# The last layer of a fused attention, router and expert kernel: unit banks, low parts and the order at the end

### Which function is being tuned?

```python
def _moe_ref(x, expert_emb, tau, w1, w2):          # N, D, E, F = 1536, 512, 8, 1024
    ...
    for e in range(E):
        mask = expert_idx == e
        ...
        h = np.maximum(x[mask] @ w1[e], 0.0)
        out[mask] = gate_w[mask, None] * (h @ w2[e])
    return out.astype(np.float32)

def _moe2_ref(x, w_in, w_out, a, b):               # w_in 512 x 2048, w_out 2048 x 512
    h = x @ w_in
    h2 = h * h
    h3 = h2 * h
    P = a[0] + a[1] * h + a[2] * h2 + a[3] * h3
    Q = 1.0 + np.abs(b[0]) * np.abs(h) + np.abs(b[1]) * h2
    g = P / (Q + 1e-06)
    return (g @ w_out).astype(np.float32)
```

### Which lines change?

In the last layer the hidden units go round three PSUM banks (0 to 2) where they had two, the denominators have one bank (4) where they had two, and the output banks are 6, 7, 3 and 5. TensorE waits for VectorE's cubic of step s - 3; ScalarE waits for the Newton step of s - 1 before it writes a denominator. Low parts 5 to 7 of w_in are made by VectorE ahead of the loop of steps, low parts 0 and 1 of w_out by GpSimd ahead of its first hidden low part. A weight slot is loaded again by halves: its w1 pieces once the hidden products of its expert are done, its w2 pieces once the second products are. The counts of the router are kept as 16-bit numbers, read without a mask. At the end TensorE, and VectorE in its two halves, go in another order.

```diff
@@ -26,6 +26,7 @@
 NLC = TOK // LC
 LT = LC // P
 STEPS = FF // P
+OWN_LOWS = (0, 1, 5, 6, 7)
 HW = D + E
 GCOL, TCOL = H * HW, H * HW + 1
 XW = H * HW + 2
...
@@ -91,7 +92,7 @@
         seen = nsq[:, 0:2]
         pos_i = sb("pos_i", [P, NT], I32)
         tok_sorted = sb("tok_sorted", [P, NT], I32)
-        table = sb("table", [1, 3, E], I32)
+        table = sb("table", [1, 3, E, 2], U16)
         ready_n = EQ[0:1, 3, 0:1].bitcast(I32)
 
         def weight_slot(n):
@@ -220,9 +221,8 @@
         def bounds(eng, e, rows=(0, 1, 2)):
 
             bottom, top = (0, 1, 0), (E + 5, E + 6, TOK)
-            loaded = [nc.values_load(table[0:1, r, bass.ds(e, 1)], engines=[eng.engine], min_val=bottom[r], max_val=top[r],
-                                     skip_runtime_bounds_check_because=WHY) for r in rows]
-            return [nc.s_assert_within(v & 4095, bottom[r], top[r], skip_runtime_bounds_check_because=WHY) for v, r in zip(loaded, rows)]
+            return [nc.values_load(table[0:1, r, bass.ds(e, 1), 0], engines=[eng.engine], min_val=bottom[r], max_val=top[r],
+                                   skip_runtime_bounds_check_because=WHY) for r in rows]
 
         def start_of(eng, i):
 
@@ -231,7 +231,7 @@
         def column(off, lo, i):
             return nc.s_assert_within(off + CH * i - CH * lo, 0, TOK, skip_runtime_bounds_check_because=WHY)
 
-        out_bank = tuple(PS[:, b, :] for b in (6, 7, 2, 3))
+        out_bank = tuple(PS[:, b, :] for b in (6, 7, 3, 5))
         GH, GL = (x[:, :, :].rearrange("p (g a) t -> p g (a t)", a=2) for x in (HH, HL))
 
         def own(x, c, k):
@@ -242,13 +242,13 @@
 
             if done:
                 return last_den[:, :]
-            return PS[:, 4 + s % 2, 0:LC // 2 if s == NLC * STEPS - 1 else LC]
+            return PS[:, 4, 0:LC // 2 if s == NLC * STEPS - 1 else LC]
 
         parts = (slice(0, LC // 2), slice(LC // 2, LC))
 
         def low_count(matrix, p):
 
-            order = (tuple((E, n) for n in range(5)) + ((E + 1, 0), (E + 1, 1), (E, 5), (E + 1, 2), (E, 6), (E + 1, 3), (E, 7), (E + 1, 4)))
+            order = tuple((E, n) for n in range(8)) + tuple((E + 1, n) for n in (2, 3, 4))
             return 8 * E + order.index((matrix, p)) + 1
 
         block = ctx.enter_context(nc.Block())
@@ -284,8 +284,11 @@
                     sp.dma_start(RAW[par][:, p, :].rearrange("p (f m) -> p f m", f=2),
                                  src[at:at + CH, :].rearrange("(f p) m -> p f m", p=P)).then_inc(raw_in[par][p // 2], 16)
 
-            def load_expert(e, par):
+            def load_expert(e, par, free=None):
                 load_columns(par, w1[bass.ds(e, 1)].rearrange("a r c -> (a r) c"), range(4))
+                if free is not None:
+
+                    sp.wait_ge(y_ps, 2 * free)
                 load_rows(par, w2[bass.ds(e, 1)].rearrange("a r c -> (a r) c"), range(4, 8), 4)
 
             load_head(1, 1)
@@ -344,7 +347,8 @@
             def used_up(e):
 
                 end, = bounds(sp, e, (1,))
-                sp.wait_ge(y_ps, 2 * end)
+                sp.wait_ge(h_ps, 4 * end)
+                return end
 
             sp.wait_ge(rows_known, 1)
             lo, hi = bounds(sp, 0, (0, 1))
@@ -356,19 +360,20 @@
                 for n in range(2):
                     lo, hi = bounds(sp, 2 * ep + n + 1, (0, 1))
                     second_chunk(lo)
-                    used_up(2 * ep + n)
-                    load_expert(2 * ep + n + 2, n)
+                    load_expert(2 * ep + n + 2, n, used_up(2 * ep + n))
                     more_chunks(lo, hi)
             lo, total = bounds(sp, E - 1, (0, 1))
             second_chunk(lo)
-            used_up(E - 2)
-            load_columns(0, w_in, range(8))
+            end = used_up(E - 2)
+            load_columns(0, w_in, range(4))
+            sp.wait_ge(y_ps, 2 * end)
+            load_columns(0, w_in, range(4, 8))
             more_chunks(lo, total)
 
 
-            sp.wait_ge(h_ps, 4 * total)
+            used_up(E - 1)
             load_rows(1, w_out, range(4), 0)
-            used_up(E - 1)
+            sp.wait_ge(y_ps, 2 * total)
             load_rows(1, w_out, range(4, 8), 0)
             sp.wait_ge(rows_sent, 32 * NT)
 
@@ -642,15 +647,15 @@
                     pe.wait_ge(yl_done, KD * c)
                 if start and j % 2 == 0:
                     pe.wait_ge(w_low, low_count(E, j // 2))
-                if needed(s - 1):
-
-                    pe.wait_ge(w_done, s - 1)
+                if needed(s - 2):
+
+                    pe.wait_ge(w_done, s - 2)
                 for k in range(KD):
                     if start and j == 0 and k % 2 == 0:
 
                         pe.wait_ge(first_low, k // 2 + 1)
                     m = slice(k * CH + (j % 2) * P, k * CH + (j % 2 + 1) * P)
-                    last = cut_products(PS[:, j % 2, :], HIGH[0][:, j // 2, m], LOW[0][:, j // 2, m], LX[(c + 1) % 2][:, k, :],
+                    last = cut_products(PS[:, s % 3, :], HIGH[0][:, j // 2, m], LOW[0][:, j // 2, m], LX[(c + 1) % 2][:, k, :],
                                         own(YL, c, k), k == 0, k == KD - 1)
                 last.then_inc(g3_done, 1)
 
@@ -667,10 +672,10 @@
             def second_product(c, j, start):
                 pe.wait_ge(gl_done, STEPS * c + j + 1)
                 if start and j % 2 == 0:
-                    if j < 10:
+                    if j // 2 in OWN_LOWS:
+                        pe.wait_ge(last_lows, OWN_LOWS.index(j // 2) + 1)
+                    else:
                         pe.wait_ge(w_low, low_count(E + 1, j // 2))
-                    else:
-                        pe.wait_ge(last_lows, j // 2 - 4)
                 for t in range(LT):
                     if j == 0 and c:
 
@@ -690,20 +695,18 @@
                     elif c:
                         second_product(c - 1, STEPS + j - LAG, c == 1)
 
-            for t in range(2):
-                for j in range(STEPS - LAG, STEPS - 1):
-                    pe.wait_ge(gl_done, STEPS * (NLC - 1) + j + 1)
-                    second_tile(NLC - 1, j, t)
-            second_tile(NLC - 1, STEPS - LAG, 2)
-            pe.wait_ge(end_lows, 1)
-            second_tile(NLC - 1, STEPS - 1, 0)
-            second_tile(NLC - 1, STEPS - 1, 1)
-            second_tile(NLC - 1, STEPS - LAG, 3)
-            second_tile(NLC - 1, STEPS - 2, 2)
-            pe.wait_ge(end_lows, 2)
-            second_tile(NLC - 1, STEPS - 1, 2)
-            second_tile(NLC - 1, STEPS - 2, 3)
-            second_tile(NLC - 1, STEPS - 1, 3).then_inc(g4_done, 1)
+            c = NLC - 1
+            pe.wait_ge(gl_done, NLC * STEPS - 2)
+            for t in range(LT):
+                second_tile(c, STEPS - 3, t)
+            pe.wait_ge(gl_done, NLC * STEPS - 1)
+            for n in range(2):
+                for t in (2 * n, 2 * n + 1):
+                    second_tile(c, STEPS - 2, t)
+                pe.wait_ge(end_lows, n + 1)
+                for t in (2 * n, 2 * n + 1):
+                    last = second_tile(c, STEPS - 1, t)
+            last.then_inc(g4_done, 1)
 
         @block.scalar
...
@@ -888,7 +891,7 @@
                 nc.scalar.activation(own(YT, c, t), out_bank[t], ACT.Copy).then_inc(o_act, 1)
 
             def magnitudes(s, cols=slice(0, LC)):
-                h = PS[:, s % 2, cols]
+                h = PS[:, s % 3, cols]
                 nc.scalar.activation(AH[:, cols], h, ACT.Abs).then_inc(ah_done, 1)
                 if needed(s - 1):
 
@@ -897,6 +900,9 @@
 
             def denominators(s, cols=slice(0, LC), done=0):
                 act.wait_ge(ah_done, s + 1 + done)
+                if needed(s):
+
+                    act.wait_ge(r_done, s)
                 nc.scalar.activation(den_of(s, done), AH[:, cols], ACT.Identity, scale=abs_b[:, 1:2], bias=abs_b[:, 0:1]).then_inc(t_done, 1)
 
             def inverses(s, cols=slice(0, LC), done=0):
@@ -1061,6 +1067,13 @@
                 n = LT * c + t
                 nc.gpsimd.indirect_dma_start(out, bass.IndirectOffsetOnAxis(ap=tok_sorted[:, n:n + 1], axis=0), own(YT, c, t), None).then_inc(rows_sent, 16)
 
+            def own_low(p):
+
+                pool.wait_ge(w_high, 8 * (E + 1) + p + 1)
+                nc.gpsimd.tensor_tensor(LOW[1][:, p, :], RAW[1][:, p, :], HIGH[1][:, p, :].bitcast(F32), ALU.subtract).then_inc(last_lows, 1)
+
+            for p in OWN_LOWS[:2]:
+                own_low(p)
             for c in range(NLC):
                 for j in range(STEPS):
                     if STEPS * c + j < NLC * STEPS - 1:
@@ -1068,9 +1081,7 @@
                     if c == 0 and j in (0, 2, 4, 6):
                         high_piece(E + 1, 1, 4 + j // 2).then_inc(w_high, 1)
                     if c == 0 and j in (7, 9, 11):
-                        p = 5 + (j - 7) // 2
-                        pool.wait_ge(w_high, 8 * (E + 1) + p + 1)
```

(47 more changed lines are left out.)

### What did one profiled run look like?

The page is one execution under the profiler, slowest core; times in us unless marked ns, Lnnn a source line. Parts: engine busy times, 40 slices in busy tenths (PEclk is TensorE's granted clock), DMA queues, the critical chain, the costliest instruction groups (busy, mean ns, idle before and its releaser), DMA issues.

```text
span 777.9 us, 14448 instructions
## 1 busy us (share of the span) xinstructions
PE 745.7 (96%) x4809; PEld 666.6 (86%) x4810; DVE 609.9 (78%) x1016; ACT 463.0 (60%) x896; POOL 377.5 (49%) x345
## 2 busy tenths in 40 slices
PE   7899999999999988999999999889899999999996
PEld 4799999999999966999999999777688888888884
DVE  5788888888888988765666756699997887787774
ACT  4777888778887872222122222376676776777663
POOL 3667766776566207664344442943451332224222
PEclk9999999999999996999999999999999999999999
DMA  9411112111140059376544675600000010001001
GB/s 263 105 36 32 41 31 47 34 30 40 31 152 1 1 190 311 88 243 238 200 154 159 234 242 192 244 1 2 0 1 1 14 41 1 0 1 41 13 1 54
DMA packets 70148, 68.28 MB, mean 88 GB/s; under 512 B 31704, under 2 KB 55128, under 8 KB 70112
## 3 DMA queue, kind: packets, MB, share of 16 engines
q1 hardware_dynamic: 67104, 60.31, 24.6%
q0 software_dynamic: 2080, 7.29, 2.5%
q10 hardware_dynamic: 928, 0.23, 0.1%
HBM read 56.99 MB, written 10.83 MB: 87 GB/s over the span
## 4 chain that ended last, share of the span: by engine, by line
PE 74%; DVE 10%; POOL 4%; ACT 4%; DMA 4%; issue 3%; SPq 1%; DVEq 1%; POOLq 0%; ACTq 0%
PE PS L589 14%; PE PS L591 14%; PE PS L590 13%; PE PS L456 8%; PE PS L430 4%; PE PS L415 4%; PE PS L416 4%; PE PS L431 4%; PE PS L397 3%; DVE w_low L1177 2%; PE PS L439 2%; POOL xs_dram L1028 2%; PE PS L389 1%; DMA w_raw<-in_moe_w_in 1%; DMA w_raw<-in_moe_w 1%
## 5 line engine op out<-in xcount | busy, mean ns | idle before, releaser
L957 POOL TENSOR_SCALAR w_high<-w_raw 128x1024 fp32r<-128x1024 f32 x80 | 103.8, 1315 | 93.7 <-DMA w_raw<-in_moe_w 78.3
L1055 POOL TENSOR_TENSOR HL<-U,HH 128x512 fp32r<-128x512 f32 x47 | 62.7, 1334 | 171.9 <-ACT HH L884 171.9
L1193 DVE TENSOR_TENSOR PTL<-PS,PTH 128x384 fp32r<-128x384 f32 x192 | 98.2, 552 | 32.7 <-ACT PTH L769 32.2
L1177 DVE TENSOR_TENSOR w_low<-w_raw,w_high 128x1024 fp32r<-128x1024 f32 x77 | 110.6, 1462 | 1.3 <-issue 1.1
L769 ACT ACTIVATE PTH<-PS 128x384 fp32r<-128x384 f32 x192 | 83.8, 489 | 43.2 <-PE PS L456 42.4
L1106 DVE TENSOR_REDUCE NM<-PS 128x1 f32<-128x768 f32 x96 | 91.0, 949 | 0.2 <-PE PS L416 0.2
L743 ACT ACTIVATE PR<-PS,NM 128x768 f32<-128x768 f32 x96 | 87.2, 908 | 0.9 <-DVE NM L1106 0.9
L456 PE MATMUL PS<-consts,PR 128*128 128x128 f32 x576 | 81.2, 277 | 3.2 <-ACT PR L743 3.2
L589 PE MATMUL PS<-LX,w_high 128*128 128x512 f32 x192 | 75.5, 393 | 8.7 <-DVE U L1423 7.9
L589 PE MATMUL PS<-w_high,HH 128*128 128x512 f32 x192 | 74.9, 390 | 2.2 <-POOL HL L1055 1.1
L589 PE MATMUL PS<-XH,w_high 128*128 128x256 f32 x256 | 73.6, 288 | 2.3 <-DVE XL L1347 1.6
(11 more groups left out here) (222 smaller groups left out, 1945.1 us busy)
## 6 DMA issues: line engine op xcount, KB each, us to landing
w_raw<-in_moe_w SPq DMA_DIRECT2D x64, 512.0 KB, 7.9
xs<-xs_dram SPq DMA_DIRECT2D x8, 578.0 KB, 3.9
w_raw<-in_moe_w_in SPq DMA_DIRECT2D x8, 512.0 KB, 8.8
w_raw<-in_moe_w_out SPq DMA_DIRECT2D x8, 512.0 KB, 6.6
QK<-in_q SPq DMA_DIRECT2D x16, 192.0 KB, 3.2
V<-in_v SPq DMA_DIRECT2D x16, 192.0 KB, 2.4
QK<-in_k SPq DMA_DIRECT2D x15, 192.0 KB, 3.4
x_dram<-XO SPq DMA_DIRECT2D x1, 1728.0 KB, 7.3
```

The costliest lines, as they stand in the source:

```text
L957: return nc.gpsimd.tensor_scalar(HIGH[par][:, p, :], RAW[par][:, p, :], 1.0, 0.0, ALU.mult, ALU.add)
L1055: nc.gpsimd.tensor_tensor(GL[:, s % 4, :], U[s % 2][:, :], GH[:, s % 4, :].bitcast(F32), ALU.subtract).then_inc(gl_done, 1)
L1177: nc.vector.tensor_tensor(LOW[par][:, p, :], RAW[par][:, p, :], HIGH[par][:, p, :].bitcast(F32), ALU.subtract).then_inc(w_low, 1)
L1193: nc.vector.tensor_tensor(PTL[i // GT][:, 3 * hf:3 * hf + 3, at:at + P], pt_bank[hf].rearrange("p (a q) -> p a q", a=3), PTH[i // GT][:, 3 ...
```

### How fast was the old version?

| | |
|---|---|
| time, median of 3 (lowest to highest) | 777.53 us (777.08 to 777.7) |
| profiled execution, its own time | 780.06 us |
| profiled execution, span | 777.9 us |
| mean granted TensorE clock (1 is full) | 0.985 |
| PE busy | 745.7 us (96%), 4809 instructions |
| DVE busy | 609.9 us (78%) |
| ACT busy | 463.0 us (60%) |
| POOL busy | 377.5 us (49%) |
| PE busy, 520 to 540, 540 to 560, 560 to 580 us | 18.80, 17.10, 20.00 us |
| DVE busy in the same stretches | 19.53, 19.49, 19.31 us |
| PE, DVE busy, 620 to 740 us | 120.00, 95.12 us |

### Did it help?

Change in run time: -0.98%.

| | before | after |
|---|---|---|
| median (lowest to highest), 4 runs each | 777.31 us (777.06 to 777.7) | 769.82 us (769.21 to 769.96) |
| ratio, 95% interval | | 0.9902, 0.9885 to 0.9919 |
| span of the profiled execution | 777.9 us | 767.2 us |
| its own time | 780.06 us | 769.21 us |
| PE busy | 745.7 us | 740.7 us |

A forecast was written before the change was run, and what follows sets the result against it. TensorE was taken to bound the kernel, held back in the last layer by other engines. 777.5 - 4.0 (layer) - 1.6 (end) = 771.9, raised to 772.4 us for GpSimd sharing with VectorE; range 770.4 to 775.4.

The forecast's parts named there:

- the 7.9 us of waits: Last layer before step 11: TensorE waited 7.9 us in five pieces for VectorE's cubic; only part was to come back.
- 4.6 us of later waits: Last layer, after VectorE's third step: about 4.6 us of TensorE's 7.9 us of waiting was to go.
- 0.6 lost at the start: Last layer: some 0.6 us was to be lost on the way, leaving minus 4.0 us for the layer.
- Reloading by halves brings weights that nobody waited for: 0: Loading of weight slots: reloading by halves was to gain 0, since nobody waited for those weights.
- GpSimd's two low parts: Before GpSimd's first hidden low part: 2.8 us each instead of 1.2, moving that part to about 514 us from 510.1.
- The seven high parts: GpSimd at the last layer's start: high parts made from 499.8 us at about 1 us each.
- VectorE's three low parts ahead of the loop: Ahead of the last layer's loop: fit into VectorE's 5.35 us of idle time; first step starts about 1 us later.
- The end: Kernel's end: new order finishes the last two tiles near 770.0, but GpSimd's four sends let only 1.6 us through.
- The 0.5 us put on top: GpSimd's two low parts: sharing with VectorE may lengthen them, so 772.4 us was said instead of 771.9.
- The way to a slower kernel: GpSimd's earlier high parts slow VectorE about 1 us per expert, its two low parts exceed 4 us each: 779.5 us; slower 0.05.

### Why was the prediction right in its direction and short in its size?

The main cause of the 7.5 us is that TensorE no longer stands waiting for VectorE in the layer's first eleven steps: those waits fell from 7.9 to 3.3 us, and the stretch of the 48 steps went from 257.15 to 251.45 us, 5.7 of the 7.5 us. Three parts of the change are needed for it: with two unit banks put back the kernel took 773.2 us, with the low parts put back into VectorE's steps 772.55, and with a weight slot reloaded only when its expert is quite done ("whole slots") 774.9, against some 769.3 for the whole change beside the same kernel before. Alone only the reload by halves was run: 776.5 us against 777.03, nothing that can be measured. The prices of the parts add up to 12 us and more, so each is a price with the others in place.

Point by point:

- That VectorE's cubic, which frees a unit bank, held back TensorE, and that only part of the 7.9 us of waits would return, since VectorE is itself full: right. The size was low: 4.0 us were forecast for the layer, from 4.6 us of later waits less 0.6 lost at the start. Behind the start of the second products the layer became 5.1 us shorter (244.8 to 239.7 us; the three waits that went there are 4.1 us in the list, so a wait costs more than is listed for it), and ahead of it 0.6 us shorter (12.3 to 11.75 us after the first magnitude) instead of losing the 0.6.
- "Reloading by halves brings weights that nobody waited for: 0", and with it that GpSimd's two low parts, which stand before the first hidden low part, make it late: this is the step that failed, and the one that put the time outside the range. Zero was true of the kernel before, where nobody waited. But the same change gives GpSimd two more low parts at a place where it had 1.7 us to spare. Against the kernel with whole slots, in which the layer starts at the same time within 0.2 us, the reload by halves starts the load of w_in 9 us earlier (461.7 against 470.7 us) and GpSimd's seven high parts 9.5 us earlier (485.5 against 495.0); its two low parts are over at 505.1 us instead of 511.2, 2.8 us before they could delay anything. The price of the step is 5.6 us: 774.9 us with whole slots against 769.3.
- The forecast missed by 2.6 us and not by 5.6 because a second error had the other sign; that is luck. Whole slots are what it reckoned with, and that kernel took 774.9 us, 2.5 more than the 772.4 forecast. It had the first hidden low part end 12.5 us after the first magnitude (514 against 501.5 us); with whole slots it ended at 15.0, with the halves at 11.6. The seven high parts, reckoned at 7.1 us as before, took 11.0 with whole slots, with low parts of VectorE beside them for 7.1 of the 11.0 us (before, for none of it).
- VectorE's three low parts ahead of the loop were to delay its first step by about 1 us. They took 2.26 us each where they had taken 1.22, and put it off from 1.97 to 5.29 us behind the first magnitude, 3.3 us. The bank wait of 2.0 us that is left in the layer comes from that.
- The clock of TensorE was not in the forecast. It played no part in the trace of the kernel after (1.00 all through the first steps; its three other executions took 0.6 to 0.75 us longer at a lower mean clock, 0.985 to 0.987 against 0.991, and were not traced). With whole slots it fell to 0.50 behind the waits, which cost 1.6 us; with two unit banks it cost about 2.9 us of the 3.8 by which the layer was longer.
- The end was forecast at 1.6 us and brought 1.03; with the old order put back that stretch was 1.04 us longer. As forecast, the sends of GpSimd set the end, but the first of them waits for ScalarE, which copies the first tile only behind the high part of the second half, at 757.88, though TensorE had finished it by 757.24.
- The experts were forecast at 0 and brought 0.68 us (168.81 to 168.13). With whole slots and the rest of the change it was 168.15, with the halves alone 168.75: so it is not the loading. What is left that acts there is the table of 16-bit counts, read without a mask; it was not run by itself.
- The 0.5 us put on top for GpSimd and VectorE slowing each other was a guess at a real effect, in the wrong place: it costs in VectorE's early low parts and in GpSimd's high parts, and the halves had taken its worst out.
- The way to a slower kernel (779.5 us, a figure whose sum is not laid out) did not come: the experts' stretch became shorter, and the two low parts on GpSimd took 3.3 us each, not over 4.

Sum as forecast: 4.0 + 1.6 + 0 - 0.5 = 5.1 us. As measured: 5.7 + 1.0 + 0.7 = 7.4 us.

### What carries over to other kernels?

An earlier transfer that nobody waited for is not worth zero in a change that gives its consumer more work: lay out the consumer's whole queue again with all parts of the change in place, and ask where it is just in time. A part tried alone says little here: the reload by halves gave 0.5 us alone, within the noise, and cost 5.6 us when taken out. And work moved into idle time is to be costed at its duration beside what the other engines do there, not at its duration elsewhere.

### What did the runs show of the hardware?

VectorE's low parts of 128x1024 took 1.22 us with GpSimd idle for most of the time (before, 517.4 us) and 2.26 us each while GpSimd made high or low parts (after). GpSimd is slowed too: its seven high parts took 7.1 us before, while VectorE was idle or had an operand in PSUM, and 11.0 to 13.0 beside VectorE's low parts. Which instruction suffers can be read in the timeline of the whole change with weight slots reloaded whole, while GpSimd makes its two low parts (506.0 to 511.2 us), DVE:

```profile
505.88 0.69 DVE L1445 SCALAR_TENSOR_TENSOR R<-PS,R 128x512 f32<-128x512 f32 x1
506.60 2.32 DVE L1447 SCALAR_TENSOR_TENSOR U<-U,minus_a,R 128x512 f32<-128x512 f32 x1
508.85 0.69 DVE L1426 TENSOR_TENSOR PS<-PS,AH 128x512 f32<-128x512 f32 x1
509.45 0.67 DVE L1431 TENSOR_TENSOR U<-U,PS 128x512 f32<-128x512 f32 x1
510.16 0.75 DVE L1433 SCALAR_TENSOR_TENSOR U<-U,minus_a,PS 128x512 f32<-128x512 f32 x1
```

Those with one operand in PSUM keep their 0.67 to 0.75 us; the one that reads U and R, both in SBUF, goes from 0.75 to 2.32. The Trainium skill, SBUF — State Buffer, section "SBUF: two separate sides", says that GpSimd and a VectorE instruction with two SBUF inputs lock one pair of ports for a whole instruction, the other being held off; the trace agrees as to which instructions are slowed (2.32 us against 0.67 to 0.75). Who held the pair at what time it does not show.

TensorE's granted clock went to 0.50, its 1.2 GHz, behind a wait of 2.4 us (whole slots) and one of 4.6 us (two unit banks), while in the whole change it stayed at 1.00 behind waits of 2.0 and 1.3 us. The length of the wait alone does not decide: with the old order at the end, which differs only behind the layer's last step, it fell to 0.50 from 506 to 508 us behind a wait of 1.85 us. With the halves alone it fell to 0.50 from 508 to 510 us behind waits of 1.51 and 2.28 us, and in the kernel before it stayed at 1.00 behind the same two (1.51 and 2.27 us):

```profile
508.00:510.00 2.00, 2.00 (x7) 1.52 (x6) 1.97 (x4) 1.55 (x4) 0.00 (x0) 0.50 0.00 0
512.00:514.00 2.00, 2.00 (x10) 1.65 (x9) 1.97 (x4) 1.55 (x4) 0.05 (x1) 1.00 0.00 0
```

(halves alone, then before; the second stretch lies as far behind the same wait). What the lower clock costs depends on what follows. It was 1.6 us with whole slots and about 2.9 us with two unit banks. In the kernel with the old end it cost nothing that shows, 251.31 us for the layer's steps against 251.45: TensorE would have waited for the first hidden low part in any case. Matmuls of zeros in the waits kept it at 1.00 in the one trace taken. So an early wait can be dearer than it looks.
